# A third k buffer, score levels read in two groups, and new orders in a fused attention and two-MLP kernel

**Profile.** The page is one execution under the profiler, slowest core; times in us unless marked ns, Lnnn a source line. Parts: engine busy times, 40 slices in busy tenths (PEclk is TensorE's granted clock), DMA queues, the critical chain, the costliest instruction groups (busy, mean ns, idle before and its releaser), DMA issues.

```text
span 793.5 us, 25802 instructions
## 1 busy us (share of the span) xinstructions
PE 749.8 (95%) x10624; PEld 634.6 (80%) x10624; DVE 494.6 (62%) x1075; ACT 445.3 (56%) x967; POOL 158.0 (20%) x242
## 2 busy tenths in 40 slices
PE   2669989999999999999999999999999999999997
PEld 2549778778897888888788888788888788888886
DVE  6795986866658657647747646755746852543333
ACT  5786875765656736644745645664664672433322
POOL 5342240231321312211312120321320310000000
PEclk9988999999999999999999999999999999999999
DMA  6606725945543560632542543534354333344652
GB/s 177 216 23 196 257 71 198 331 185 198 192 147 121 194 220 34 241 138 89 201 163 90 179 161 127 200 112 143 103 193 146 120 121 126 119 159 143 212 192 91
DMA packets 34021, 125.54 MB, mean 158 GB/s; under 512 B 5104, under 2 KB 10608, under 8 KB 33904
## 3 DMA queue, kind: packets, MB, share of 16 engines
q1 hardware_dynamic: 33264, 123.13, 44.4%
q10 hardware_dynamic: 640, 0.75, 0.4%
HBM read 105.39 MB, written 17.30 MB: 155 GB/s over the span
## 4 chain that ended last, share of the span: by engine, by line
PE 81%; DMA 6%; DVE 5%; ACT 4%; issue 3%; SPq 2%; DVEq 0%; ACTq 0%
PE hid L667 24%; PE acc L684 23%; PE flex L648 11%; PE flex L617 10%; PE flex L547 4%; PE flex L631 3%; DMA w<-split_w 2%; PE flex L587 2%; PE flex L574 2%; PE flex L562 1%; ACT att L1056 1%; ACT r_right L1056 1%; PE flex L598 1%; SPq L405 1%; DVE r_t L839 1%
## 5 line engine op out<-in xcount | busy, mean ns | idle before, releaser
L667 PE MATMUL hid<-y_hi,w 128*128 128x512 f32 (+1 forms) x624 | 202.6, 382 | 1.6 <-DMA w<-split_w 0.8
L684 PE MATMUL acc<-g_hi,w 128*128 128x512 f32 (+1 forms) x624 | 199.9, 380 | 1.9 <-DVE g_lo L928 1.3
L1291 POOL TENSOR_TENSOR k_t<-k_t,w_up 128x256 f32<-128x256 f32 x120 | 86.2, 734 | 296.0 <-PE flex L547 253.6
L924 DVE TENSOR_TENSOR act<-act 128x512 f32<-128x512 f32 (+1 forms) x104 | 70.0, 673 | 113.4 <-ACT g_hi L1056 113.2
L667 PEld LDWEIGHTS hid<-y_hi,w 128*128 128x128 f32 x624 | 115.0, 188 | 25.2 <-DMA w<-split_w 2.2
L684 PEld LDWEIGHTS acc<-g_hi,w 128*128 128x128 f32 x624 | 114.9, 188 | 24.3 <-issue 2.1
L1056 ACT ACTIVATE r_right<-r_t 64x256 f32<-64x256 f32 x240 | 100.1, 417 | 34.9 <-DVE r_t L839 31.8
L667 PE MATMUL hid<-y_lo,w 128*128 128x512 f32 (+1 forms) x312 | 116.7, 374 | 0.0
L684 PE MATMUL acc<-g_lo,w 128*128 128x512 f32 (+1 forms) x312 | 116.7, 374 | 0.0
L1056 ACT ACTIVATE act<-hid 128x512 f32<-128x512 f32 (+1 forms) x104 | 58.6, 564 | 97.7 <-PE hid L667 97.2
L648 PE MATMUL flex<-ln_hi,out_hi 128*128 128x256 f32 x288 | 81.6, 283 | 0.0
(11 more groups left out here) (114 smaller groups left out, 1200.3 us busy)
## 6 DMA issues: line engine op xcount, KB each, us to landing
w<-split_w SPq DMA_DIRECT2D x88, 768.0 KB, 4.5
split_w<-w SPq DMA_DIRECT2D x16, 768.0 KB, 6.0
r_t<-in_rT SPq DMA_DIRECT2D x11, 512.0 KB, 6.7
w_t<-in_wT SPq DMA_DIRECT2D x11, 512.0 KB, 5.2
k_t<-in_kT SPq DMA_DIRECT2D x11, 512.0 KB, 6.4
v_n<-in_vN SPq DMA_DIRECT2D x12, 384.0 KB, 3.9
out<-o_stage SPq DMA_DIRECT2D x5, 768.0 KB, 4.3
o_stage<-in_w2in SPq DMA_DIRECT2D x16, 192.0 KB, 3.7
```

Source lines behind the costliest of these rows:

```text
L667: last = mm(hid[:, cols], w2[:, step % RING, w, k * P:(k + 1) * P], y[:, k, cols], start=n == 0, stop=n == len(terms) - 1)
L684: last = mm(acc[:, d, cols], w2[:, step % RING, w, rows], gx[:, step % 2, cols], start=j == 0 and n == 0, stop=j == final and n == 2, skip ...
L924: e.tensor_tensor(act[:, step % 2, cols], act[:, step % 2, cols], act[:, step % 2, cols], ALU.mult).then_inc(g_ready, 1)
L1291: e.tensor_tensor(halves(k_t[K_BUF[l + 1]][:, half(h)], l)[:, :, 0, :], left, right_w, ALU.mult).then_inc(k_ready[h], 1)
```

**Old kernel.**

| what | before |
|---|---|
| median of three runs | 794.82 us |
| runs | 796.51, 793.86, 794.82 us |
| the profiled execution: span | 793.5 us |
| TensorE (PE) busy | 749.8 us, 95% |
| VectorE (DVE) busy | 494.6 us, 62% |
| ScalarE (ACT) busy | 445.3 us, 56% |
| GpSimd (POOL) busy | 158.0 us, 20% |
| mean granted TensorE clock | 0.994 |

**Computes.**

```python
# 4 batches, 8 heads, 768 steps, 48 channels a head
for t in range(S):
    cur = np.einsum('bhd,bhe->bhde', u[None] * kt, vt)
    y[:, :, t] = np.einsum('bhd,bhde->bhe', rt, state + cur)
    state = wt[:, :, :, None] * state + np.einsum('bhd,bhe->bhde', kt, vt)
...
h = x @ w_in
sm = e / (np.sum(e, axis=-1, keepdims=True) + 1e-09)     # e = exp(h - max)
solu = h * sm
ln = (solu - mu) / np.sqrt(var + 1e-06) * g_ln
x = ln @ w_out
...
h = x @ w_in
r = np.maximum(h, 0.0)
out = (r * r) @ w_out
```

**Patch.**

- `k_t` has three buffers in place of two. Levels 0 to 4 each write another buffer than they read; only the last carry is in place. All five odd-step halves are copied by `side` (two more a half and unit), and the next carry and product wait for them.
- From the third unit on the scores of levels 0, 1 and 2 lie side by side in PSUM (columns 256, 128, 384), and those of levels 3 and 4 with level 5 in the same places; TensorE waits for VectorE once, before level 3, in place of before levels 2 and 4.
- From the second unit on the state product goes into the two PSUM banks of the first MLP. It waits for the last result of the first MLP there, no longer for the copies of the attention's output; the first matmul of the first MLP waits for the added state.
- The load of k waits for level 3 in place of 4, that of v also for the output's product.
- The Bacc object takes `dynamic_dma_scratch_size=1024`.
- All five tables of orders are new.

```diff
-K_BUF = (0, 1, 1, 0, 0, 1, 1)
+K_BUF = (0, 1, 2, 0, 1, 2, 2)
...
-LCOL, FCOL = (256, 128), 384
+LCOL, PAIR_COL, FCOL = (256, 128, 384, 256, 128), (256, 128), 384
+SIDES = IN_BK
...
 ACT_AT = [
-    {"side": ((0, 2), (7, 11), (14, 18)), "right": ((1, 6), (5, 9), (10, 12), (13, 15), (16, 17)), "place": (19, 21), "level5": (20, 22), "k_natural":
-     24, "output": 27, "x_high": 29, "repack": 28, "piece": {0: 3, 1: 4, 2: 8, 3: 23, 4: 25, 5: 26}},
-    {"side": ((0, 1), (12, 13), (15, 22)), "right": ((3, 4), (7, 6), (9, 8), (14, 10), (18, 19)), "place": (20, 24), "level5": (21, 25), "k_natural":
...
+    {"repack": 31, "side": ((0, 1), (6, 4), (8, 12), (15, 16), (19, 20)), "right": ((2, 3), (9, 10), (11, 13), (14, 17), (21, 22)), "place": (23,
+     24), "level5": (25, 26), "k_natural": 27, "output": 30, "x_high": 33, "piece": {0: 5, 1: 7, 2: 18, 3: 28, 4: 29, 5: 32}},
+    {"repack": 36, "side": ((3, 0), (5, 1), (11, 14), (12, 17), (18, 19)), "right": ((6, 7), (9, 8), (13, 10), (20, 15), (25, 24)), "place": (27,
+     28), "level5": (29, 30), "k_natural": 32, "output": 34, "x_high": 38, "exp": (16, 21), "squares": (22, 26), "ln_high": (31, 33), "narrow":
...
-        k_t = [sb(f"k_t{n}", [P, Q * T]) for n in range(2)]
+        k_t = [sb(f"k_t{n}", [P, Q * T]) for n in range(3)]
...
+        def state_banks(u):
+
+            return flex[:, MLP1:MLP1 + 2] if u else flex[:, 0:2]
+
+        def score_col(u, l):
+
+            return PAIR_COL[l % 2] if u < G else LCOL[l]
+
+        def written_with(u, l):
+
+            return l | 1 if u < G else l // 3 * 3 + 2
...
             def bonus(u, h):
 
                 pe.wait_ge(bonus_ready[h], u + 1)
-                wait(pe, state_ready, u)
+                wait(pe, x_ready if u != 1 else state_ready, u * 2 if u != 1 else 1)
...
                     pe.wait_ge(k_ready[h], level_count(u, l - 1))
-                    if l % 2:
-                        pe.wait_ge(side_ready[h], level_count(u, l // 2, 3))
-                    elif u >= G:
-                        pe.wait_ge(level_taken[h], scores_taken(u, l - 1))
+                    pe.wait_ge(side_ready[h], level_count(u, l - 1, SIDES))
+                    if u >= G:
+                        if l == 3:
+                            pe.wait_ge(level_taken[h], scores_taken(u, l - 1))
+                    elif l % 2:
+                        pass
...
             def state_step(u):
 
-                pe.wait_ge(x_ready, u * 2 + 2)
+                pe.wait_ge(knat_ready, (u + 1) * 2)
+                pe.wait_ge(vn_in, (u + 1) * 16)
+                if u:
+                    pe.wait_ge(ynew_ready, u * KD)
+                else:
+                    pe.wait_ge(x_ready, 2)
...
-                    wait(pe, ynew_ready, u * KD)
+                    if u < NU - 1:
+                        pe.wait_ge(state_ready, u + 1)
+                    else:
+                        pe.wait_ge(ynew_ready, u * KD)
...
-                v.wait_ge(level_mm[h], level_count(u, l | 1))
+                v.wait_ge(level_mm[h], level_count(u, written_with(u, l)))
...
                 else:
                     pool.wait_ge(k_ready[h], level_count(u, l - 1))
+                    pool.wait_ge(side_ready[h], level_count(u, l - 1, SIDES))
                     pool.wait_ge(w_ready, u * LEVELS + l)
-                if l % 2:
-                    pool.wait_ge(level_mm[h], level_count(u, l))
-                    pool.wait_ge(side_ready[h], level_count(u, l // 2, 3))
+                    if l == 1:
+                        wait(pool, knat_mm, (u - 1) * 2 + h + 1)
+                    else:
+                        pool.wait_ge(level_mm[h], level_count(u, l if l == IN_BK else l - 2))
+                        pool.wait_ge(bonus_ready[h], u + 1)
...
-                    for n in range(LEVELS // 2):
-                        if i == at["side"][n][h]:
-                            side(u, 2 * n, h)
+                    for l in range(SIDES):
+                        if i == at["side"][l][h]:
+                            side(u, l, h)
...
-    nc = bacc.Bacc("TRN2", target_bir_lowering=False, num_devices=1)
+    nc = bacc.Bacc("TRN2", target_bir_lowering=False, num_devices=1, dynamic_dma_scratch_size=1024)
```

More of the change, by code:

```diff
@@ L50 @@
 SP_AT = [
[L51 to L62, removed]
+    {"load_w": 2, "load_odd": 3, "load_k": 0, "repack": 5, "load_r": 6, "load_v": 9, "load": {6: 1, 5: 4, 7: 7, 8: 8}},
@@ new lines @@
+    {"load_w": 0, "load_odd": 6, "load_k": 1, "repack": 5, "load_r": 3, "load_v": 8, "keep": {8: 7}, "load": {10: 2, 9: 4}},
+    {"load_w": 11, "load_odd": 15, "load_k": 14, "repack": 16, "load_r": 12, "load_v": 17, "keep": {9: 1, 10: 3, 12: 6, 11: 8, 13: 10, 14: 13},
+     "load": {11: 0, 12: 2, 13: 4, 14: 5, 16: 7, 15: 9}},
+    {"load_w": 5, "load_odd": 17, "load_k": 18, "repack": 16, "load_r": 11, "load_v": 21, "keep": {16: 2, 15: 3, 17: 4, 18: 10, 19: 12, 21: 13,
+     20: 15, 22: 20}, "load": {17: 0, 18: 1, 19: 6, 20: 7, 21: 8, 22: 9, 23: 14}, "load_w2": {16: 19}},
@@ new lines @@
+    {"load_w": 13, "load_odd": 10, "load_k": 9, "repack": 14, "load_r": 0, "load_v": 15, "keep": {23: 3}, "load_w2": {18: 1, 17: 2, 20: 4, 19: 5,
+     21: 6, 22: 7, 23: 8, 24: 11, 25: 12, 26: 16}},
+    {"load_w": 3, "load_odd": 9, "load_k": 5, "repack": 10, "load_r": 1, "load_v": 12, "store": 14, "load_w2": {3: 0, 4: 2, 5: 4, 6: 6, 7: 7, 8:
+     8, 9: 11, 10: 13}},
+    {"load_w": 3, "load_odd": 8, "load_k": 7, "repack": 10, "load_r": 6, "load_v": 13, "load_w2": {12: 0, 11: 1, 13: 2, 14: 4, 16: 5, 15: 9, 17:
+     11, 18: 12}},
@@ L63 @@
 ]
 PE_AT = [
[L65 to L82, removed]
+    {"level": ((2, 0), (4, 3), (8, 5), (9, 7), (10, 12), (11, 14)), "bonus": (1, 6), "k_natural": 15, "output": 16, "state": 17, "read_state": 13},
@@ new lines @@
+    {"level": ((4, 1), (5, 3), (10, 11), (13, 12), (16, 14), (17, 15)), "bonus": (2, 6), "k_natural": 19, "output": 22, "state": 26, "read_state":
+     21, "hidden1": ((0, 7), (8, 9)), "ln": (18, 20), "narrow": (23, 24, 25)},
+    {"level": ((0, 7), (5, 8), (12, 13), (18, 22), (19, 23), (24, 26)), "bonus": (4, 9), "k_natural": 33, "output": 37, "state": 41, "read_state":
+     36, "hidden1": ((2, 6), (15, 16)), "ln": (27, 32), "narrow": (35, 38, 39), "up": (1, 3, 11, 17, 21, 25, 30, 40), "down": (29, 10, 14, 20, 28,
+     31, 34, 42)},
@@ new lines @@
+    {"level": ((1, 0), (8, 11), (9, 12), (22, 19), (23, 20), (24, 21)), "bonus": (10, 7), "k_natural": 29, "output": 35, "state": 42,
+     "read_state": 33, "hidden1": ((3, 5), (15, 16)), "ln": (28, 34), "narrow": (37, 38, 40), "up": (4, 6, 14, 18, 26, 30, 32, 39), "down": (2, 13,
+     17, 25, 27, 31, 36, 41)},
+    {"level": ((3, 2), (8, 7), (10, 11), (19, 21), (20, 22), (26, 23)), "bonus": (6, 9), "k_natural": 32, "output": 39, "state": 42, "read_state":
+     38, "hidden1": ((4, 5), (14, 16)), "ln": (29, 33), "narrow": (36, 37, 40), "up": (0, 13, 15, 18, 25, 28, 30, 35), "down": (1, 12, 17, 24, 27,
+     31, 34, 41)},
@@ new lines @@
+    {"level": ((1, 0), (7, 11), (9, 12), (20, 21), (23, 22), (24, 25)), "bonus": (10, 8), "k_natural": 32, "output": 40, "state": 39,
+     "read_state": 38, "hidden1": ((4, 6), (16, 17)), "ln": (28, 31), "narrow": (34, 35, 36), "up": (2, 5, 13, 18, 26, 29, 33, 37), "down": (3, 14,
+     15, 19, 27, 30, 41, 42)},
+    {"level": ((5, 6), (8, 7), (12, 9), (20, 19), (21, 22), (23, 24)), "bonus": (11, 10), "k_natural": 32, "output": 36, "state": 42,
+     "read_state": 35, "hidden1": ((1, 2), (15, 16)), "ln": (27, 31), "narrow": (37, 38, 40), "up": (0, 4, 14, 18, 26, 29, 33, 39), "down": (3, 13,
+     17, 25, 28, 30, 34, 41)},
@@ L83 @@
 ]
 DVE_AT = [
[L85 to L101, removed]
@@ L102 @@
-    {"bonus": (2, 0), "carry": ((3, 1), (6, 5), (9, 8), (19, 13), (24, 18), (34, 30)), "w_products": 4, "scores": ((7, 10), (11, 12), (20, 17), (23,
-     21), (28, 29)), "output": 40, "state": 45, "x_low": 46, "max": (14, 26), "gate": (16, 31), "variance": (25, 35), "normalise": (32, 36), "ln_low":
-     (39, 41), "square": (15, 22, 27, 33, 37, 38, 42, 43), "y_low": 44},
+    {"bonus": (1, 3), "carry": ((2, 4), (6, 7), (9, 11), (12, 14), (16, 22), (26, 0)), "w_products": 5, "scores": ((13, 15), (18, 17), (20, 23),
+     (24, 25), (27, 28)), "output": 30, "state": 31, "x_low": 34, "piece": {0: 8, 1: 19, 2: 21, 3: 29, 4: 32, 5: 33}, "masks": 10},
@@ new lines @@
+    {"bonus": (1, 0), "carry": ((3, 2), (6, 5), (10, 8), (15, 12), (19, 18), (32, 35)), "w_products": 4, "scores": ((7, 20), (14, 22), (23, 26),
+     (25, 28), (27, 29)), "output": 38, "state": 42, "x_low": 40, "max": (11, 16), "gate": (17, 24), "variance": (21, 30), "normalise": (33, 34),
+     "ln_low": (36, 37), "y_low": 41, "piece": {6: 9, 7: 13, 8: 31, 9: 39}},
+    {"bonus": (0, 1), "carry": ((2, 4), (5, 8), (11, 10), (15, 22), (21, 28), (45, 42)), "w_products": 3, "scores": ((16, 14), (18, 19), (20, 24),
```

(108 more changed lines are left out.)

**Estimate beforehand.** TensorE was taken to bound the kernel almost everywhere, with idle time to win at the start. Minus 3.5, minus 2.0, minus 0.5 and plus 2.5 sum to 3.5 us less: 791.3 us, between 785 and 797.

**Effect.** New time over old: 1.0502, so slower.

The kernel after takes 835.30 us (median of 4 runs, 832.69 to 837.52), the kernel before 795.27 us beside it: 1.0502 times as long, with a 95% interval of 1.0467 to 1.0536. That is 40.0 us slower.

The account below looks back on a forecast made before the run.

Parts of the forecast that it names:

- The bound of the middle: Middle of the kernel: TensorE busy 59.91 of 60 us, so no wait taken away there can shorten anything; no matmul removed.
- the strongest rival: Rival in the experiments: five odd-step copies and one reading of three levels make TensorE wait for other engines; no chance given.
- a small thing to regain around 55 us: At 50 to 60 us, granted clock averaging 0.71: a shorter gap could return a little clock; left out of the sum.
- The third weight piece: First unit: ScalarE stood 3.52 us before this late piece, r copies queued behind; converting it after most copies: minus 3.5 us.
- The second term: Second unit: last odd-step copy now precedes the other half's placing and level 5 copies; score product waited until 58.8: minus 2.0.
- ScalarE set the pace of the start: First unit: four added odd-step copies a unit, 1.7 us of ScalarE, count whole; in the second about half: plus 2.5.
- The prediction's way to a slower time: First two units: five odd-step copies ahead of r copies stretch both, clock low longer; 798 us; slower overall given 0.19.

**Why the prediction was wrong.**

**The bound of the middle was read as a shelter; this is the step that failed.** The prediction took TensorE's 59.91 us of work in 60 to mean that the change could act only at the start, since it removes no product and no wait counts there. A full engine can't get faster, but it can be starved, and the new order of TensorE's own queue was given no price. That order groups the score products of three levels, so that up to 256 small products follow one another (six half-levels of scores and two bonus products). Each comes with a weight load, and the instructions of such a burst run out: between 126 and 726 us TensorE stood 24.9 us with no semaphore to wait for (2.9 us before). All of these stops stand at the end of a block of 256 of its instructions, and those of 1.3 us and more each end 1.2 to 1.6 us after a 16 KB packet of instructions had landed.

**The main cause of the 40 us is these bursts, and the halved score products show it.** With half of the score products left out from the third unit on and every order kept, the kernel after took 799.31 us, 36.0 less, while the same cut in the kernel before was worth 1.9 us (793.34 against 795.27, no difference clear of noise). The difference between the kernels fell from 40.0 to 6.0 us: some 34 us hang on how densely the small instructions stand. Waits for other engines' results, the strongest rival, could show in the cut kernel just as well, since no wait was taken away; they came to 5.2 us there between 126 and 726 us. The larger scratch for DMA descriptors, which the change also brings, stayed in the cut kernel and is not the 34 us; no run tested it alone.

**The clock was looked at in the wrong place.** The prediction saw it only as a small thing to regain around 55 us. After the stops in the middle it fell: in the stretch from 126 to 726 us the mean granted clock is 0.97 instead of 1.00. Six pieces of it, 30.7 us together, ran at 1.2 GHz, each beginning during a stop or at most 1.2 us after one; in the kernel before there is none. After a 2.2 us stop the nine large products of one MLP step took 4.0 us instead of 2.1. TensorE worked for 27.8 us of the 30.7, which at twice the clock would have been half, so the clock cost about 14 us (an estimate) beside the 22 us of added stops: a stop costs more than its length.

**The start went the other way, and its terms were mis-sized.** The third weight piece was to give back 3.5 us. That number is the length of a transfer in the chain of waits; ScalarE itself had stood idle for it only 0.95 us, by its timeline, and was working through the rest. In the kernel after ScalarE's waits for VectorE's r products stay (6.1 us by 66 us, 5.8 before), and the copy of the first unit's output starts at 33.86 us instead of 31.22. The second term, 2.0 us for an odd-step copy that stood behind other copies in the second unit, did not show: TensorE's wait for that copy, 3.03 us before, is gone, but a score product there now waits 4.07 us for VectorE to read scores. The prediction had ScalarE set the pace of the start; the waits point to VectorE. Until 126 us TensorE's waits that ScalarE ended fell from 16.7 to 12.6 us, those that VectorE ended rose from 4.4 to 15.2, and those that GpSimd ended from 1.5 to 4.0. The three longest of VectorE are these:

```profile
PE flex L655 <- DVE solu L924: 4.5, 1, 4.5
PE flex L563 <- DVE att L822: 4.1, 1, 4.1
PE flex L641 <- DVE x_lo L890: 3.6, 1, 3.6
```

TensorE's products of the first two turns end at 83.6 us instead of 76.6, a loss of 7.0 us, about what remains of the 40 when the bursts are defused (6.0). Which part of the change loses it was settled only in part: with VectorE's weight work moved out of the first unit's way, on top of an order of TensorE's queue with short bursts, these products ended at 81.7 us, 1.6 us sooner, while the time of the whole kernel did not tell (827.79 against 828.07 us). The prediction's way to a slower time, the added copies stretching the first units to 798 us, is not shown.

**Breaking up the bursts in TensorE's order alone does not give the time back.** Two such orders took 828.07 and 833.22 us. They cut the stops to 5.6 and 7.0 us, but raised the waits for data from 2.2 to 13.3 and 16.5 us. With TensorE's order kept and the bursts thinned to half of the products, the waits were 5.2 us, so most of them come from the moved products: the orders of the other engines are part of the problem as soon as TensorE's is changed.

**What to carry to other kernels.**

An engine that is busy 59.91 of 60 us still has something to lose: look at what feeds its instructions, and count the instructions in a row that take about ten nanoseconds each, not only their busy time. Where "issue" ends an idle time in the middle of a loop without waits, set the packets of the instruction queue beside it, and count the engine's instructions up to each such place. And size a gain by the idle time of the engine that waited, not by the length of the transfer that the chain names.

**What the runs showed of the hardware.**

- TensorE's stops without a releaser between 126 and 726 us, fifteen in the kernel after and five before, all stand at the same place in a block of 256 of its instructions. It went on 1.2 to 1.6 us after the packet had landed, and entered no block less than 2.16 us after its packet had started. Products of 32 columns ran at 11.6 ns each before one of these stops (100 in 1.16 us).
- Leaving out half of the 32 products of a half-level group saved almost nothing where few stops stood in the way: 1.9 us for the whole kernel before, with an interval of the ratio that includes 1 (0.9956 to 1.0007).
- VectorE's r products took 537 ns each in the middle of the kernel after and 435 ns before, the same operation of the same size (rows below, of after and then of before). Those that ran beside no instruction of GpSimd took 420 ns in both kernels; 29 of the 90 after and 15 of the 90 before overlapped one, and took 784 and 511 ns on average.

```profile
L863 DVE TENSOR_TENSOR r_t<-r_t,w_up 128x256 f32<-128x256 f32 x90 | 46.5, 537 | 4.6 <-ACT r_right L1080 4.5
```

```profile
L839 DVE TENSOR_TENSOR r_t<-r_t,w_up 128x256 f32<-128x256 f32 x90 | 37.5, 435 | 10.7 <-ACT r_right L1056 10.6
```
